# Halving GpSimd's low-part subtraction for each unit of weights

## The chip, the cores and the metric

The program runs on one core of a Trainium2 chip. The metric is the device time of one execution in microseconds. The engines go by the profile's names: PE is TensorE's matmul (PEld its weight load), DVE is VectorE, ACT is ScalarE, POOL is GpSimd, SP is SyncE, from whose queue nearly all transfers are issued.

## The reference

```python
def _attn_ref(q, k, v, tau):                       # q, k, v: (4, 8, 576, 64)
    scores = scale * np.matmul(q, k.transpose(0, 1, 3, 2))
    thresh = np.max(scores, axis=-1, keepdims=True) - tau
    scores = np.where(scores >= thresh, scores, -1000000000.0)
    scores = scores - np.max(scores, axis=-1, keepdims=True)
    attn = np.exp(scores)
    attn = attn / (np.sum(attn, axis=-1, keepdims=True) + 1e-09)
    return np.matmul(attn, v).astype(np.float32)
...
x = attention output as (2304, 512)
h = x @ w_in;  g = h * clip(h + 3, 0, 6) / 6;  x = g @ w_out      # 512 -> 2048 -> 512
h = x @ w_in2; r = max(h, 0); g = r * r;       y = g @ w_out2     # the same sizes
```

Everything is fp32. The kernel writes each fp32 operand of a matmul as a sum of a rounded high part and a low part (the operand minus its high part), and adds three products: high by high, high by low, low by high.

## The kernel before, in words

The 2304 tokens are cut into five blocks of 384, 512, 512, 512 and 384. A block passes through four stages, two for each of the two dense layers (each stage covers half of the 2048 inner columns), and a stage has 16 units: eight that multiply by a 128-column piece of the first matrix, eight that multiply by pieces of the second. A unit is 128 x 512 weights and twelve matmuls (L774, L775, L776, the three products for each of four slices). There are 64 units in a block and 320 in all. The weights of all units are read again for every block.

The order of work is written out by hand in ticks: each engine has its own loop over ticks, and in each tick it does fixed steps in a fixed order. Attention for block 0 fills the first `LEAD` ticks (no units run then); after it, each tick runs one unit on PE, and the attention tiles of the next block are dealt out over the ticks of the current one. Block 4 has no attention beside it.

The path of a unit's weights goes through three engines. SP loads `w_raw` into a ring of `RING = 4` slots. ACT makes the high part `w_hi` (L460), after PE is done with the unit that held the slot. POOL makes the low part `w_lo` (`lower_unit`, L399) as `w_raw - w_hi`; the semaphore `w_lo_ready` tells PE that the unit can start and SP that the slot of `w_raw` can be loaded again. ACT and POOL prepare the unit that is three ahead of PE's.

In each tick POOL does, in this order: `empty_rows` (a difference `above`, L406, that waits for two thresholds from DVE, and `flat`, L411), the low parts of k and q for a later head (L381, L386), `lower_unit`, the low part of v (L393). All wait in one queue, so `lower_unit` stands behind the wait for DVE's threshold.

In each tick DVE does the row maximum `top` (L589) and the threshold `edge` (L594), the low part of the gated activations `g_lo` (L650), the low part of the transposed probabilities `p_lo` (L615, L620), the gating itself `g_raw` (L641, L644), the mask (L601), then `den` and `rinv` (L607, L611) and the low parts of the dense inputs `x_lo` (L633 for the first layer, L671 for the second). Of these, `edge`, `g_lo` and `x_lo` read two operands from SBUF, `den` reads SBUF and writes SBUF, and the others have an operand in PSUM or one tensor operand alone.

PE's unit waits for `w_lo_ready`, for a free PSUM bank, and in the first unit of a stage's half for `x_lo` or `g_lo`:

```python
pe.wait_ge(w_lo_ready, g + 1)
if group >= BANKS and (k < FC or k % 2 == 0):
    pe.wait_ge(bank_free, group - BANKS + 1)
```

Of the kernel before, what the change touches and what calls it, by code (L numbers as in the profile page):

```python
# [6 lines left out]
ALU = mybir.AluOpType  # L7
# [136 lines left out]
def slot_of(tick):  # L144

    g = tick - LEAD
    if not 0 <= g < len(BLOCKS) * SLOTS:
        return None
    return g, g // SLOTS, g // UNITS % STAGES, g % UNITS
# [19 lines left out]
def build(nc, q_in, k_in, v_in, weights, tau, yT):  # L169
    with ExitStack() as ctx:  # L170
        def sb(name, shape, dt=F32):
            return ctx.enter_context(nc.sbuf_tensor(name, shape, dt))
# [42 lines left out]
        w_raw = sb("w_raw", [P, RING, 4, P])  # L215
        w_hi = sb("w_hi", [P, RING, 4, P], F32R)
        w_lo = sb("w_lo", [P, RING, 4, P], F32R)
# [52 lines left out]
        def f32(ap):  # L270
            return ap.bitcast(F32)
# [10 lines left out]
        def q_slots(h):  # L282

            job = JOBS[h // 2]
            first = SPAN - job.length if h % 2 == 0 else REM
            return slice(first, first + job.length)
# [82 lines left out]
        @block.gpsimd  # L369
        def _(pool):  # L370
            nc.gpsimd.memset(ident[:], 0.0).then_inc(ident_zero, 1)
            pool.wait_ge(ident_zero, 1)
            nc.gpsimd.affine_select(out=ident[:], in_=ident[:], compare_op=ALU.not_equal, fill=1.0, base=0,
                                    pattern=[[-1, P]], channel_multiplier=1).then_inc(ident_ready, 1)

            def lower_qk(h):
                if h < 2:
                    return
                x = h % 2
                pool.wait_ge(k_hi_ready, h + 1)  # L380
                nc.gpsimd.tensor_tensor(k_lo[:, x], k_raw[x][:], f32(k_hi[:, x]),  # L381
                                        ALU.subtract).then_inc(k_lo_ready, 1)
                rows = q_st[x][D:P, q_slots(h)]
                pool.wait_ge(q_hi_ready, h + 1)
                pool.wait_ge(k_lo_ready, h - 1)
                nc.gpsimd.tensor_tensor(rows, q_raw[x][D:P, 0:JOBS[h // 2].length], f32(rows),  # L386
                                        ALU.subtract).then_inc(q_lo_ready, 1)
                pool.wait_ge(q_lo_ready, h - 1)

            def lower_v(h):  # L390
                x = h % 2
                pool.wait_ge(v_hi_ready, h + 1)
                nc.gpsimd.tensor_tensor(v_st[:, x, :, v_lo_at[x]], v_raw[x][:], f32(v_st[:, x, :, v_hi_at[x]]),  # L393
                                        ALU.subtract).then_inc(v_lo_ready, 1)

            def lower_unit(unit):
                slot = unit % RING
                pool.wait_ge(w_hi_ready, unit + 1)
                nc.gpsimd.tensor_tensor(w_lo[:, slot], w_raw[:, slot], f32(w_hi[:, slot]),  # L399
                                        ALU.subtract).then_inc(w_lo_ready, 1)  # L400

            def empty_rows(pair):

                cols = slice(2 * pair % PROBS, 2 * pair % PROBS + 2)
                pool.wait_ge(edge_ready, 2 * pair + 2)
                nc.gpsimd.tensor_tensor(above[:, cols], edge[:, cols, 1], top[:, cols],  # L406
                                        ALU.subtract).then_inc(above_ready, 1)
                pool.wait_ge(above_ready, pair + 1)
                if pair >= 2:
                    pool.wait_ge(prob_ready, 2 * pair - 2)  # L410
                nc.gpsimd.tensor_scalar(flat[:, cols], above[:, cols], 0.0, 1.0 / (S + 1e-9), ALU.is_gt,  # L411
                                        ALU.mult).then_inc(flat_ready, 1)

            for tick in range(TICKS):
                if tick < LEAD:
                    if tick == LEAD - 3:
                        for unit in range(3):
                            lower_unit(unit)
                    for h in SPLIT_QK_AT[tick]:
                        lower_qk(h)  # L420
                    for p in (SHARE_AT + [[]] * 1)[tick + 1]:
                        empty_rows(p)
                    for h in SPLIT_V_AT[tick]:
                        lower_v(h)
                else:
                    for p in (SHARE_AT + [[]] * 1)[tick + 1]:
                        empty_rows(p)
                    for h in SPLIT_QK_AT[tick]:
                        lower_qk(h)
                    now = slot_of(tick)  # L430
                    if now and now[0] + 3 < len(BLOCKS) * SLOTS:
                        lower_unit(now[0] + 3)
                    for h in SPLIT_V_AT[tick]:
                        lower_v(h)
# [425 lines left out]
```

## Time and profile before

| | us |
|---|---|
| median of 3 runs | 1158.98 (1158.28 to 1159.07) |
| the profiled execution, its own time | 1161.63 |
| its span, first to last instruction | 1159.8 |
| PE busy in the span | 1086.6 (94%) |
| DVE busy | 802.8 (69%) |
| ACT busy | 783.6 (68%) |
| POOL busy | 670.4 (58%) |

The busy times come from one execution. Those of DVE and POOL include time in which an instruction has begun but makes no progress, so a mean that stands above the shortest of the same shape is to be looked at. A wait is shown as idle time before the instruction that waited, with the engine that ended it.

### The profile page before, as it was taken

How to read it: one execution, taken by the hardware profiler on the slowest of the kernel's cores; microseconds unless marked ns; L12 is line 12 of the kernel's file. 1: busy time of each engine (PE TensorE's matmuls, PEld its weight loads, DVE VectorE, ACT ScalarE, POOL GpSimd, SP SyncE). 2: the span in 40 equal slices, each digit the busy share in tenths (PEclk: the TensorE clock that was granted, in tenths of full speed). 3: DMA queues.
4: the chain of work that ended last, by engine and by line, in shares of the span. 5: the costliest groups of instructions: out<-in, count | busy, mean ns of one | idle time of the engine just before them, and what ended most of it. 6: DMA issues, size and time to landing. Idle time of an engine off the chain costs nothing.

```text
span 1159.8 us, 17479 instructions
## 1 busy us (share of the span) xinstructions
PE 1086.6 (94%) x5776; PEld 961.9 (83%) x5776; DVE 802.8 (69%) x1524; ACT 783.6 (68%) x1370; POOL 670.4 (58%) x658
## 2 busy tenths in 40 slices
PE   3676998899999999999999999999999999999998
PEld 3566898889898888788888788888888888899998
DVE  5886879787858787878486978684757775554433
ACT  4766878677757787767476767684757576555543
POOL 1333667657755676667464756476555654456564
PEclk9866999899999999999999999999999999999999
DMA  4121434433443343344433433344333323344442
GB/s 144 41 61 44 141 121 134 130 96 111 140 146 109 105 120 100 118 125 120 139 112 102 125 110 98 96 135 143 109 105 87 110 70 88 93 134 128 126 127 91
DMA packets 76842, 128.56 MB, mean 111 GB/s; under 512 B 8656, under 2 KB 26064, under 8 KB 76752
## 3 DMA queue, kind: packets, MB, share of 16 engines
q1 hardware_dynamic: 76320, 127.04, 37.5%
q8 instruction: 47, 0.77, 0.3%
q10 hardware_dynamic: 432, 0.39, 0.1%
q14 instruction: 43, 0.35, 0.1%
HBM read 122.68 MB, written 4.72 MB: 110 GB/s over the span
## 4 chain that ended last, share of the span: by engine, by line
PE 73%; DVE 14%; issue 5%; ACT 4%; POOL 3%; DMA 0%; ACTq 0%; POOLq 0%; DVEq 0%
PE bank L774 19%; PE bank L776 19%; PE bank L775 18%; PE scores L744 5%; PE turned L756 4%; PE pv L769 3%; PE pv L768 3%; DVE top L589 2%; DVE p_lo L615 2%; DVE g_lo L650 2%; DVE prob L601 2%; DVE den L607 2%; ACT prob L473 2%; DVE edge L594 1%; POOL w_lo L399 1%
## 5 line engine op out<-in xcount | busy, mean ns | idle before, releaser
L399 POOL TENSOR_TENSOR w_lo<-w_raw,w_hi 128x512 fp32r<-128x512 f32 x320 | 425.6, 1339 | 148.1 <-ACT w_hi L460 143.3
L774 PE MATMUL bank<-x_hi,w_hi 128*128 128x512 f32 (+1 forms) x640 | 240.7, 376 | 9.6 <-DVE x_lo L671 7.4
L774 PE MATMUL bank<-g_hi,w_hi 128*128 128x512 f32 (+1 forms) x640 | 240.0, 375 | 5.6 <-DVE g_lo L650 5.5
L776 PE MATMUL bank<-x_hi,w_lo 128*128 128x512 f32 (+1 forms) x640 | 237.4, 371 | 0.0
L776 PE MATMUL bank<-g_hi,w_lo 128*128 128x512 f32 (+1 forms) x640 | 236.8, 370 | 0.0
L775 PE MATMUL bank<-x_lo,w_hi 128*128 128x512 f32 (+1 forms) x640 | 236.8, 370 | 0.0
L775 PE MATMUL bank<-g_lo,w_hi 128*128 128x512 f32 (+1 forms) x640 | 236.2, 369 | 0.0
L460 ACT ACTIVATE w_hi<-w_raw 128x512 fp32r<-128x512 f32 x320 | 199.7, 626 | 42.0 <-PE bank L776 41.1
L406 POOL TENSOR_TENSOR above<-edge,top 128x2 f32<-128x2 f32 x72 | 25.5, 355 | 295.6 <-DVE edge L594 295.6
L650 DVE TENSOR_TENSOR g_lo<-g_raw,g_hi 128x512 fp32r<-128x512 f32 (+1 forms) x160 | 141.6, 885 | 30.6 <-ACT g_hi L510 30.1
L482 ACT ACTIVATE p_hi<-turned 128x640 fp32r<-128x640 f32 x144 | 100.9, 701 | 88.7 <-PE turned L756 87.8
L589 DVE TENSOR_REDUCE top<-scores 128x1 f32<-128x576 f32 x132 | 99.5, 754 | 85.4 <-PE scores L744 85.1
L466 ACT ACTIVATE prob<-scores,edge 128x576 f32<-128x576 f32 x132 | 97.4, 738 | 73.4 <-DVE edge L594 72.3
L774 PEld LDWEIGHTS bank<-x_hi,w_hi 128*128 128x128 f32 x640 | 121.5, 190 | 25.0 <-DVE x_lo L671 9.3
L774 PEld LDWEIGHTS bank<-g_hi,w_hi 128*128 128x128 f32 x640 | 120.7, 189 | 21.0 <-DVE g_lo L650 8.4
L776 PEld LDWEIGHTS bank<-x_hi,w_lo 128*128 128x128 f32 x640 | 120.9, 189 | 16.0
L601 DVE SCALAR_TENSOR_TENSOR prob<-scores,edge,prob 128x576 f32<-128x576 f32 x132 | 107.4, 814 | 38.2 <-ACT prob L466 37.2
L776 PEld LDWEIGHTS bank<-g_hi,w_lo 128*128 128x128 f32 x640 | 120.4, 188 | 15.9
L775 PEld LDWEIGHTS bank<-x_lo,w_hi 128*128 128x128 f32 x640 | 121.3, 190 | 12.9
L775 PEld LDWEIGHTS bank<-g_lo,w_hi 128*128 128x128 f32 x640 | 120.8, 189 | 12.8
L615 DVE TENSOR_TENSOR p_lo<-turned,p_hi 128x512 fp32r<-128x512 f32 x144 | 98.5, 684 | 45.0 <-ACT p_hi L482 44.6
L473 ACT ACTIVATE prob<-prob,flat,rinv 128x576 f32<-128x576 f32 x144 | 116.7, 860 | 17.2 <-DVE rinv L611 16.7
(66 smaller groups left out, 1832.3 us busy)
## 6 DMA issues: line engine op xcount, KB each, us to landing
w_raw<-weights SPq DMA_DIRECT2D x320, 256.0 KB, 2.8
k_raw<-k_in SPq DMA_DIRECT2D x64, 288.0 KB, 2.8
v_raw<-v_in SPq DMA_DIRECT2D x64, 160.0 KB, 2.2
yT<-y_out SPq DMA_DIRECT2D x12, 256.0 KB, 3.2
q_raw<-q_in SPq DMA_DIRECT2D x14, 192.0 KB, 3.0
q_raw<-q_in SPq DMA_DIRECT2D x16, 160.0 KB, 2.8
q_raw<-q_in SPq DMA_DIRECT2D x16, 128.0 KB, 2.7
q_raw<-q_in SPq DMA_DIRECT2D x16, 96.0 KB, 2.6
```

What stands on the lines that cost most here:

```text
L399: nc.gpsimd.tensor_tensor(w_lo[:, slot], w_raw[:, slot], f32(w_hi[:, slot]), ALU.subtract).then_inc(w_lo_ready, 1)
L460: nc.scalar.activation(w_hi[:, slot], w_raw[:, slot], ACT.Copy).then_inc(w_hi_ready, 1)
L466: nc.scalar.activation(prob[:, t % PROBS].rearrange("p (h s) -> p h s", h=2), scores_of(t), ACT.Exp, bias=edge[:, t % PROBS, 0:1], scale=S ...
L473: nc.scalar.activation(prob[:, i], prob[:, i], ACT.Identity, bias=flat[:, i:i + 1], scale=rinv[:, i:i + 1]).then_inc(prob_ready, 1)
L482: nc.scalar.activation(parts_of(t, p_hi, slice(0, FULL + 1)), turned_as(t, slice(0, P + FULL * P)), ACT.Copy).then_inc(p_hi_ready, 1)
L589: nc.vector.tensor_reduce(top[:, i:i + 1], scores_of(t), AX_XY, ALU.max).then_inc(top_ready, 1)
L601: nc.vector.scalar_tensor_tensor(out=e, in0=scores_of(t), scalar=edge[:, i, 1:2], in1=e, op0=ALU.is_ge, op1=ALU.mult, accum_out=total[:, i ...
L615: nc.vector.tensor_tensor(parts_of(t, p_lo, slice(0, FULL)), turned_as(t, slice(P, P + FULL * P)), f32(parts_of(t, p_hi, slice(1, FULL + 1 ...
L650: nc.vector.tensor_tensor(g_lo[:, k, size], g_raw[:, k % 2, size], f32(g_hi[:, k, size]), ALU.subtract).then_inc(g_lo_ready, 1)
L774: nc.tensor.matmul(out, w_hi[:, slot, i], moving_hi, start=first, stop=False)
L775: nc.tensor.matmul(out, w_hi[:, slot, i], moving_lo, start=False, stop=False)
L776: return nc.tensor.matmul(out, w_lo[:, slot, i], moving_hi, start=False, stop=last)
```

## The change

`lower_unit` issues two subtractions instead of one. The first takes the first two of the four 128-column slices of the unit, the second the other two. The semaphore `w_lo_ready` rises after the second one. There is no wait between the two.

```diff
             def lower_unit(unit):
                 slot = unit % RING
                 pool.wait_ge(w_hi_ready, unit + 1)
-                nc.gpsimd.tensor_tensor(w_lo[:, slot], w_raw[:, slot], f32(w_hi[:, slot]),
+                nc.gpsimd.tensor_tensor(w_lo[:, slot, 0:2], w_raw[:, slot, 0:2], f32(w_hi[:, slot, 0:2]), ALU.subtract)
+                nc.gpsimd.tensor_tensor(w_lo[:, slot, 2:4], w_raw[:, slot, 2:4], f32(w_hi[:, slot, 2:4]),
                                         ALU.subtract).then_inc(w_lo_ready, 1)
```

## Rows read from the trace of the kernel before

**Rows 1.** The page, part 1: busy us, share of the span, instructions of each engine.

```profile
PE 1086.6 (94%) x5776; PEld 961.9 (83%) x5776; DVE 802.8 (69%) x1524; ACT 783.6 (68%) x1370; POOL 670.4 (58%) x658
```

**Rows 2.** Two stretches: length, busy us of PE, PEld, DVE, ACT, POOL, granted clock, DMA.

```profile
107.00:317.00 210.00, 190.06 (x1160) 183.02 (x1159) 164.73 (x325) 159.44 (x292) 140.22 (x141) 0.96 0.41 119
317.00:1160.00 843.00, 832.74 (x4351) 722.53 (x4349) 560.24 (x1014) 555.36 (x968) 498.46 (x464) 1.00 0.39 113
```

**Rows 3.** Waits of the whole run: us in total, times, longest us.

```profile
POOL above L406 <- DVE edge L594: 295.6, 71, 14.2
POOL w_lo L399 <- ACT w_hi L460: 143.3, 123, 4.5
...
PE bank L774 <- POOL w_lo L399: 2.2, 4, 0.8
```

**Rows 4.** DVE's groups by line and shape: busy us, mean ns of one, idle before.

```profile
L650 DVE TENSOR_TENSOR g_lo<-g_raw,g_hi 128x384 fp32r<-128x384 f32 x64 | 59.3, 927 | 20.8 <-ACT g_hi L510 20.6
...
L594 DVE SCALAR_TENSOR_TENSOR edge<-coef,top,shift 128x2 f32<-128x2 f32 x144 | 54.5, 379 | 5.1
L607 DVE TENSOR_SCALAR den<-total 128x2 f32<-128x2 f32 x72 | 46.1, 641 | 2.3
```

**Rows 5.** The same lines one by one: duration ns, min/median/max.

```profile
L650 DVE TENSOR_TENSOR g_lo<-g_raw,g_hi x160: 536/691/1924, 123.3 to 1142.1; 128x512 fp32r<-128x512 f32 x96, 128x384 fp32r<-128x384 f32 x64
L594 DVE SCALAR_TENSOR_TENSOR edge<-coef,top,shift x144: 220/222/1430, 11.4 to 996.2; 128x2 f32<-128x2 f32 x144
L607 DVE TENSOR_SCALAR den<-total x72: 168/522/1465, 17.2 to 999.4; 128x2 f32<-128x2 f32 x72
```

**Rows 6.** POOL's timeline, 173 to 186 us: start us, us, instruction, merged count.

```profile
173.21 1.29 POOL L399 TENSOR_TENSOR w_lo<-w_raw,w_hi 128x512 fp32r<-128x512 f32 x1
174.47 1.61 POOL L399 TENSOR_TENSOR w_lo<-w_raw,w_hi 128x512 fp32r<-128x512 f32 x1
...
181.46 1.28 POOL L399 TENSOR_TENSOR w_lo<-w_raw,w_hi 128x512 fp32r<-128x512 f32 x1
...
183.85 4.16 POOL L399 TENSOR_TENSOR w_lo<-w_raw,w_hi 128x512 fp32r<-128x512 f32 x3
```

**Rows 7.** DVE's timeline in the same stretch.

```profile
173.30 1.62 DVE L650 TENSOR_TENSOR g_lo<-g_raw,g_hi 128x384 fp32r<-128x384 f32 x1
...
181.52 1.63 DVE L650 TENSOR_TENSOR g_lo<-g_raw,g_hi 128x384 fp32r<-128x384 f32 x1
...
184.32 0.85 DVE L594 SCALAR_TENSOR_TENSOR edge<-coef,top,shift 128x2 f32<-128x2 f32 x1
```

**Rows 8.** DVE's timeline: the first and the last instruction held up under L399.

```profile
128.88 1.09 DVE L650 TENSOR_TENSOR g_lo<-g_raw,g_hi 128x384 fp32r<-128x384 f32 x1
...
1142.06 1.02 DVE L650 TENSOR_TENSOR g_lo<-g_raw,g_hi 128x384 fp32r<-128x384 f32 x1 [0.59 <-ACT g_hi L510]
```

**Rows 9.** POOL's three wide subtractions, duration ns, min/median/max.

```profile
L399 POOL TENSOR_TENSOR w_lo<-w_raw,w_hi x320: 1267/1292/1824, 110.9 to 1149.4; 128x512 fp32r<-128x512 f32 x160
L381 POOL TENSOR_TENSOR k_lo<-k_raw,k_hi x62: 1399/1430/1902, 22.7 to 951.1; 128x576 fp32r<-128x576 f32 x62
L393 POOL TENSOR_TENSOR v_st<-v_raw,v_st x64: 857/880/1338, 16.1 to 969.9; 128x320 fp32r<-128x320 f32 x64
```

**Rows 10.** PE's timeline: three of its idle gaps, in brackets, with what ended them.

```profile
128.35 0.44 PE L774 MATMUL bank<-x_hi,w_hi 128*128 128x384 f32 x1 [0.77 <-POOL w_lo L399]
...
186.69 0.27 PE L754 MATMUL turned<-ident,prob 128*64 128x128 f32 x1 [1.54 <-DVE p_hi L620]
...
240.46 0.35 PE L766 MATMUL pv<-p_hi,v_st 128*128 128x192 f32 x1 [1.78 <-DVE p_hi L620]
```

**Rows 11.** One short stretch, columns as in rows 2.

```profile
241.30:244.70 3.40, 3.40 (x14) 3.40 (x14) 2.85 (x8) 2.99 (x7) 1.07 (x1) 0.50 0.31 93
```

**Rows 12.** POOL's timeline: four instructions at the start of the run.

```profile
0.24 0.10 POOL L853 MEMSET const-float32-0.0<- 128x1 f32 x1 [0.24 <-issue]
0.27 0.10 POOL L853 MEMSET const-float32-1.0<- 128x1 f32 x1
```

## The prediction

> **What bounds the kernel now.** The first view is the page's table of engines: PE is busy 94% of the span, POOL 58% [rows 1]. The second is a table of two stretches after the lead, in which units run on PE [rows 2]. From 107 to 317 us PE is busy 190.06 of 210 us, later 832.74 of 843. So PE sets the end, and all that any edit of another engine can return after 107 us is 19.9 + 10.3 = 30.2 us of idle PE, the short tail behind the last matmul included, and what the clock loses: a granted 0.96 over 210 us is 8% of it, 17 us, at 1.2 GHz, worth 8.4 us at 2.4 GHz. Two thirds of the prize lie before 317 us. The lead before 107 us holds no instruction of L399.
>
> The third view is the waits. POOL itself waits 295.6 us for thresholds and 143.3 us for high parts; PE waits for `w_lo` only 4 times, 2.2 us in all [rows 3]. POOL is not short of time. What makes PE wait is mostly DVE's chain of small steps (mask, `den`, `g_lo`, `p_lo`), so the fourth view is DVE's groups, and here is the point of the case. The same `edge` on 128x2 takes 222 ns at the median but 379 in the mean and 1430 at most; `den` takes 168 at least and 641 in the mean; `g_lo` on 384 columns 536 at least and 927 in the mean [rows 4, 5]. These are the DVE instructions with both operands in SBUF, or from SBUF to SBUF. Their excess is 144 x (379 - 222) = 22.6 us, 72 x (641 - 168) = 34.1 us, 64 x (927 - 540) = 24.8 us for this one form of `g_lo`, and so on with the other shapes.
>
> The timelines tell what holds them. A `w_lo` starts at 173.21 and ends at 174.50; a `g_lo` that starts at 173.30 takes 1.62 us and ends at 174.92, 0.42 after it. At 181.46 and 181.52 the same happens again [rows 6, 7]. A DVE instruction of this kind that begins under a POOL subtraction stands still until that is through its inputs. I read each such late instruction (over 40 ns above its undisturbed time) against the POOL instruction it lay under: 176 of them, 107 us; of these 110 lie under L399, 59.6 us, from the `g_lo` at 128.88 to the one at 1142.06 [rows 8]. The rest lies under the low parts of k, q and v, which the change leaves alone.
>
> **The change part by part.** *POOL's work.* No 256-column subtraction stands in the trace. From the medians, 320 columns take 880, 512 take 1292 and 576 take 1430 ns [rows 9]: (1430 - 880) / 256 = 2.15 ns a column and 880 - 688 = 192 ns fixed. Half a unit is then 192 + 550 = 742 ns. Two neighbours overlap by some 30 ns (173.21 + 1.29 against 174.47 [rows 6]), so a unit takes 1.45 us where it took 1.29: +0.15 us. Below, the fixed part might overlap wholly (+0); above, not at all (+0.19). I take 0.15, since the neighbours in the rows overlap by no more. For 320 units that is 48 us, 0 to 61, and it lies in POOL's 439 us of waits [rows 3]. The Trainium skill, GPSIMD Engine Reference, section 2.1 (Instruction dispatch), gives a call inside the cores of tens of cycles as the cost of one more instruction; as an estimate, 10 to 99 cycles at its 1.2 GHz are 8 to 83 ns, half of the row's figure, and POOL's added work would be 3 to 26 us. Nothing below uses that.
>
> Where that cover is gone, POOL is what ends PE's wait: four gaps, the longest 0.77 us [rows 3, 10]. The first two stand at the start of the units, where POOL makes four `w_lo` in a row of work before the second of them: 4 x 0.15 = 0.6. The other two have one `w_lo` ahead: 0.15 each. Sum +0.9 us.
>
> *DVE's stalls.* An instruction that comes in the first half now waits for 742 ns at most in place of 1292: it is let go 0.55 us earlier, or at once if less was left. One that comes in the second half waits 0.15 longer, for the second half ends later. Of the 110, 73 come in the first and 37 in the second part. With nothing else moved that is some 34 us less of stall. What of it reaches PE is read from the gaps, each followed back along the chain that ended last.
>
> In full for one: the gap of 1.54 us before 186.69 [rows 10]. Behind it stand `g_lo` at 181.52, held by the `w_lo` of 181.46, and `edge` at 184.32, held by the first `w_lo` of the three from 183.85 [rows 6, 7]. The `g_lo` is let go 0.55 earlier. The `edge` then comes 0.55 earlier, under the low part of v, which ends at about 184.05 for its own second-half delay: `edge` ends at 184.07 where it ended at 185.17. Both together: 1.1 us. Six more gaps have the same pattern, one late DVE instruction under L399 on the chain: before the matmuls at 225.61 (0.57, `x_lo`), 240.46 (0.43, `g_lo`; the `den` ahead of it comes in a second half), 257.8 and 261.5 together (0.55, `edge`), 412.0 (0.39, `edge`), 452.8 (0.56, `x_lo`) and 647.1 (0.45, `edge`). Sum 4.05 us. All other gaps stand behind k, q or v, or behind ACT, and get nothing. The 32 stalls from 1027 us on get nothing either: PE is busy without a pause there. Two further stalls in second halves lie on chains: +0.3.
>
> *The clock.* The gap of 1.78 us before 240.46 was followed by a stretch from 241.3 to 244.7 at a granted 0.50, which is 1.2 GHz [rows 10, 11]; the gap of 1.54 before 186.69 was followed by none. The 1.78 becomes 1.35. I take it that this stretch stays at 2.4 GHz: 3.4 / 2 = 1.7 us back. Bounds: 0 (it falls all the same) and 5.1 (two more such stretches, behind gaps that shrink).
>
> *What is late next.* A DVE instruction that gets in between the halves pushes the second half back by its reading time, up to 0.5 us. Before, it pushed back the POOL instruction after: the second `w_lo` of rows 6 took 1.61 where 1.29 is the median [rows 6, 9]. So POOL as a whole loses nothing by it, only this unit's `w_lo` is later, and PE is three units behind. SP's load of the slot waits for the same semaphore, 0.15 to 0.65 us later in a ring of four.
>
> *Sum*: -4.05 - 1.7 + 0.9 + 0.3 = -4.55 us. The profiled execution has a span of 1159.8 and a time of 1161.63, 2.65 above the median 1158.98; the sum of differences is put on the median: 1158.98 - 4.55 = 1154.4.
>
> **The rivals.** *The two halves are one for DVE: no change.* If the second half takes hold before DVE gets in, no stall shrinks. For it: between any two neighbours of before a wait stands in the program, and between the halves none; the only neighbours without one, the fills at the start, begin 30 ns apart while they take 100 [rows 12]. Against it: the two `w_lo` of rows 6 had long met their waits and lie as close as POOL runs, and still `g_lo` got in after the first, and the second was 0.3 us longer for it. Its time: 1158.98 + 0.9 = 1159.9, or 1159.0 if the work overlaps wholly. The Trainium skill, same page and section, speaks for this rival: a core starts on the next POOL instruction as soon as its own share of the last is done, whether or not the others are. By that rule there need be no moment at which all cores are off the port, and the time would be the 1159.9 of this rival. Chance 0.15.
>
> *Let go sooner, but PE gains nothing.* The seven chains have another branch almost as late (ACT's exponent, a bank not free, k's low part next on POOL). For it: more stall lies under k, q and v than is recovered. Against: in each of the seven the stalled instruction itself is on the chain. Time: -4.55 turns into -1 or so, 1158. Chance 0.13.
>
> *POOL becomes the last releaser: slower.* Place: the bursts after `empty_rows`, where up to four units are made one behind the other. Price: the 0.9 us above, and up to 0.5 us at each of the four gaps where DVE gets in between the halves of a unit that PE waits for: 0.9 + 2.0 = 2.9, and 1.0 at the units next in closeness, together 3.9. It decides from where DVE's recovery on the path is below 1.6 us; at nothing recovered the time is 1162.9. For it: POOL's lateness goes straight to PE in four places. Against: 439 us of waits on POOL. Chance 0.12.
>
> *More than forecast.* When `edge` or `den` comes out sooner it slips ahead of a k instruction that held it up to 1.4 us before; two or three of those and two more clock stretches give -10: 1149. Chance 0.10.
>
> **How the numbers follow.** Forecast 0.50 (1154.4, by itself 1151.5 to 1157). A change of under 0.2%, 2.3 us, is about what a measurement of this kernel cannot tell from none. Faster: 0.50 + 0.10 = 0.60. Within: 0.15 + 0.13 = 0.28. Slower: 0.12. The range goes from 1149.5, near the end of the larger gain, to 1160.3, which takes in the rival without change and its upper bound; outside are the slower case and about half of the larger gain.
>
> **What would show it.** POOL: 640 instructions of about 0.74 us in place of 320, busy time up by 30 to 60. DVE: mean of `g_lo`, `edge` and `den` down, the longest under L399 near 0.75 over the undisturbed time, and `g_lo` or `edge` ending between two halves. PE: the gap before 186.7 well below 1 us, none at 0.50 behind the one at 238. If instead late `g_lo` of 1.6 us remain under two halves, the first rival holds; if `w_lo` ends PE's waits more than 4 times for over 4 us, the third. Wrong from the start would be the column price, if a half takes 0.9 us.

## The result and the profile after

The change makes the kernel faster: 1147.26 us in the median (1144.71 to 1147.92) against 1158.77 (before, now of four runs), a ratio of 0.9897 with a 95% interval of 0.9880 to 0.9914. That is 11.5 us, where 4.55 were forecast, and it lies below the range. The two profiled executions are further apart than the medians, since that of before is itself 2.9 us above its median: 1147.20 against 1161.63, spans 1145.4 and 1159.8. The account by traces below is made of this pair.

The page's table of engines, after (columns as in [rows 1]):

```profile
PE 1078.5 (94%) x5776; PEld 955.1 (83%) x5776; DVE 766.3 (67%) x1524; ACT 784.5 (68%) x1370; POOL 733.3 (64%) x978
```

DVE lost 36.5 us of busy time with the same 1524 instructions. POOL gained 62.9 us in 320 more instructions. PE lost 8.1 us of busy time with the same matmuls; the table of the experiments will show that this goes with the granted clock. The table by stretches, after (columns as in [rows 2]; the first row answers to the first of [rows 2]; the second goes from the start of the first unit to the end of the last matmul):

```profile
107.00:317.00 210.00, 195.87 (x1226) 189.32 (x1226) 159.22 (x332) 163.77 (x300) 158.25 (x211) 0.99 0.44 129
...
114.20:1142.46 1028.26, 1008.64 (x5485) 893.08 (x5484) 685.37 (x1333) 712.13 (x1253) 697.82 (x919) 1.00 0.39 117
```

The same stretch before, from its first unit to its last matmul:

```profile
114.59:1156.89 1042.30, 1017.02 (x5485) 900.07 (x5484) 721.85 (x1333) 711.21 (x1253) 635.00 (x602) 0.99 0.40 115
```

Length minus busy time is PE's idle time behind the first unit: 25.28 us before, 19.62 after. The busy time of the same matmuls went from 1017.02 to 1008.64 us. So the 14.4 us between the spans are 5.7 us of gaps, 8.4 us of clock and 0.4 us of lead.

POOL's two halves one by one, after (duration ns, min/median/max; compare the first of [rows 9]):

```profile
L399 POOL TENSOR_TENSOR w_lo<-w_raw,w_hi x320: 716/740/1279, 110.5 to 1134.9; 128x256 fp32r<-128x256 f32 x160
...
L400 POOL TENSOR_TENSOR w_lo<-w_raw,w_hi x320: 722/742/1272, 111.2 to 1135.6; 128x256 fp32r<-128x256 f32 x160
```

And DVE's groups, after (compare [rows 4]):

```profile
L651 DVE TENSOR_TENSOR g_lo<-g_raw,g_hi 128x512 fp32r<-128x512 f32 x96 | 84.4, 880 | 10.0 <-ACT g_hi L511 9.5
L595 DVE SCALAR_TENSOR_TENSOR edge<-coef,top,shift 128x2 f32<-128x2 f32 x144 | 46.7, 324 | 5.1
L651 DVE TENSOR_TENSOR g_lo<-g_raw,g_hi 128x384 fp32r<-128x384 f32 x64 | 42.7, 668 | 20.5 <-ACT g_hi L511 20.0
L608 DVE TENSOR_SCALAR den<-total 128x2 f32<-128x2 f32 x72 | 29.5, 409 | 2.3
```

`g_lo` on 384 columns went from 927 to 668 ns in the mean, `edge` from 379 to 324, `den` from 641 to 409. `g_lo` on 512 columns did not improve (857 ns in the mean before, 880 now). Counted one by one as in the prediction, DVE stood still for 65.5 us where it was 107: 29.7 us under `w_lo` (59.6 before) and 20.9 under `k_lo` (31.8 before, with the instruction of `k_lo` unchanged).

The stretch that the prediction worked out in full, after, POOL and then DVE:

```profile
181.08 0.74 POOL L399 TENSOR_TENSOR w_lo<-w_raw,w_hi 128x256 fp32r<-128x256 f32 x1
181.78 1.04 POOL L400 TENSOR_TENSOR w_lo<-w_raw,w_hi 128x256 fp32r<-128x256 f32 x1
182.79 0.87 POOL L393 TENSOR_TENSOR v_st<-v_raw,v_st 128x320 fp32r<-128x320 f32 x1
```

```profile
181.15 1.09 DVE L651 TENSOR_TENSOR g_lo<-g_raw,g_hi 128x384 fp32r<-128x384 f32 x1
...
183.41 0.27 DVE L595 SCALAR_TENSOR_TENSOR edge<-coef,top,shift 128x2 f32<-128x2 f32 x1
```

The `g_lo` begins under the first half, gets in between the two, and ends at 182.24, 0.42 us behind the first half's end; the second half takes 1.04 us for it. Its 1.63 us of before [rows 7] are 1.09 now. The `edge` went from 0.85 to 0.27. And PE's transposes follow without a gap, where 1.54 us stood before [rows 10]; two other matmuls still wait. PE's timeline, after:

```profile
185.19 0.27 PE L755 MATMUL turned<-ident,prob 128*64 128x128 f32 x1
...
221.52 0.44 PE L775 MATMUL bank<-x_hi,w_hi 128*128 128x384 f32 x1 [2.40 <-DVE x_lo L672]
...
233.46 0.36 PE L767 MATMUL pv<-p_hi,v_st 128*128 128x192 f32 x1 [1.37 <-DVE p_hi L621]
```

The waits of the whole run, after (compare [rows 3]):

```profile
POOL above L407 <- DVE edge L595: 266.8, 71, 13.6
POOL w_lo L399 <- ACT w_hi L461: 100.3, 106, 4.5
...
PE bank L775 <- POOL w_lo L400: 3.4, 4, 1.2
```

POOL's longer work came out of its waits (439 us before, 367 now), and PE's four waits for it grew from 2.2 to 3.4 us.

### The profile page after: what moved, and what is told of

Same layout as the page of the kernel before. It is cut to its first block, busy times and chain, and to the rows that moved or that the text cites. A ratio compares the mean times of both kernels' runs of the same rounds, so it can differ in the third digit from the quotient of the medians.

```text
span 1145.4 us, 17799 instructions
## 1 busy us (share of the span) xinstructions
PE 1078.5 (94%) x5776; PEld 955.1 (83%) x5776; DVE 766.3 (67%) x1524; ACT 784.5 (68%) x1370; POOL 733.3 (64%) x978
## 4 chain that ended last, share of the span: by engine, by line
PE 76%; DVE 10%; POOL 5%; issue 5%; ACT 3%; DMA 0%; ACTq 0%; POOLq 0%; DVEq 0%
PE bank L775 20%; PE bank L777 19%; PE bank L776 19%; PE scores L745 5%; PE turned L757 5%; PE pv L769 3%; PE pv L770 3%; DVE top L590 2%; POOL w_lo L399 2%; POOL w_lo L400 2%; PE turned L755 1%; ACT prob L474 1%; DVE p_lo L616 1%; DVE prob L602 1%; DVE g_lo L651 1%
## 5 line engine op out<-in xcount | busy, mean ns | idle before, releaser
L399 POOL TENSOR_TENSOR w_lo<-w_raw,w_hi 128x256 fp32r<-128x256 f32 x320 | 248.5, 776 | 104.8 <-ACT w_hi L461 100.3
L400 POOL TENSOR_TENSOR w_lo<-w_raw,w_hi 128x256 fp32r<-128x256 f32 x320 | 258.9, 809 | 0.0
L651 DVE TENSOR_TENSOR g_lo<-g_raw,g_hi 128x512 fp32r<-128x512 f32 (+1 forms) x160 | 127.2, 795 | 30.4 <-ACT g_hi L511 29.5
```

Of the source, the lines that this page charges most:

```text
L399: nc.gpsimd.tensor_tensor(w_lo[:, slot, 0:2], w_raw[:, slot, 0:2], f32(w_hi[:, slot, 0:2]), ALU.subtract)
L400: nc.gpsimd.tensor_tensor(w_lo[:, slot, 2:4], w_raw[:, slot, 2:4], f32(w_hi[:, slot, 2:4]), ALU.subtract).then_inc(w_lo_ready, 1)
L651: nc.vector.tensor_tensor(g_lo[:, k, size], g_raw[:, k % 2, size], f32(g_hi[:, k, size]), ALU.subtract).then_inc(g_lo_ready, 1)
```

## The experiments

Two theories went in. **A**: the time comes from DVE being let go between two POOL instructions; what counts is how long one POOL instruction is. **B**: it comes from the shift of POOL's work by about 0.15 us a unit, which moves gaps and clock stretches about, and the length of a POOL instruction does not matter.

Each ratio of e1 to e11 is to runs of before on the same chip, whose medians were 1158.22 (e1 to e4), 1158.27 (e5 to e8) and 1158.79 us (e9 to e11). "First unit" is the start of the first unit's matmul in the profiled execution; idle and busy are PE's from there to the last matmul, read as above; held is DVE's time at a stand under `w_lo` and under all of POOL, counted one by one as in the prediction.

| run | median us | ratio (95%) | first unit | idle | busy | held under `w_lo` / all |
|---|---|---|---|---|---|---|
| before | 1158.77 | | 114.59 | 25.28 | 1017.02 | 59.6 / 107 |
| the change | 1147.26 | 0.9897 (0.9880 to 0.9914) | 114.20 | 19.62 | 1008.64 | 29.7 / 65.5 |
| the change again (e10) | 1146.07 | 0.9887 (0.9871 to 0.9903) | 112.81 | 19.92 | 1008.37 | 29.0 / 65.0 |
| late, not split (e1) | 1155.95 | 0.9977 (0.9962 to 0.9992) | 112.50 | 25.44 | 1013.21 | 58.4 / 94.0 |
| quarters (e2) | 1145.17 | 0.9889 (0.9869 to 0.9910) | 111.15 | 18.95 | 1010.35 | 30.6 / 57.9 |
| halves in units 0 to 63 (e3) | 1147.17 | 0.9903 (0.9882 to 0.9924) | 111.43 | 20.55 | 1010.58 | 59.0 / 95.8 |
| halves in units 64 to 319 (e4) | 1158.28 | 1.0007 (0.9995 to 1.0019) | 114.53 | 25.95 | 1016.28 | 30.5 / 73.7 |
| halves of units and k (e5) | 1142.13 | 0.9859 (0.9845 to 0.9872) | 114.34 | 17.13 | 1007.95 | 29.3 / 59.3 |
| halves of k alone (e6) | 1148.12 | 0.9910 (0.9895 to 0.9924) | 111.19 | 20.30 | 1011.90 | 60.7 / 92.9 |
| no low part of units (e7) | 1137.79 | 0.9820 (0.9806 to 0.9833) | 110.71 | 12.86 | 1008.40 | 2.3 / 44.6 |
| six units spared (e8) | 1145.70 | 0.9888 (0.9874 to 0.9901) | 111.83 | 18.85 | 1010.55 | 29.8 / 65.8 |
| units, k, v split, six spared (e9) | 1140.21 | 0.9837 (0.9822 to 0.9852) | 110.81 | 16.00 | 1008.70 | 30.8 / 56.0 |
| units, k split, six spared (e11) | 1143.19 | 0.9863 (0.9847 to 0.9878) | 113.78 | 17.28 | 1008.16 | 30.7 / 60.6 |

The busy time is 1008 us wherever hardly any stretch was granted 1.2 GHz behind the first unit; what stands above that is the clock's share. The first unit's start varies by 4 us between executions, over a part of the program that is nearly the same in all, so it says nothing of a kernel.

**Late, but not split (e1).** The rival of shift by itself:

```diff
-                nc.gpsimd.tensor_tensor(w_lo[:, slot], w_raw[:, slot], f32(w_hi[:, slot]),
+                nc.gpsimd.tensor_tensor(w_lo[:, slot], w_raw[:, slot], f32(w_hi[:, slot]), ALU.subtract)
+                nc.gpsimd.tensor_tensor(spare[:, slot], w_raw[:, slot, 3, 0:2], f32(w_hi[:, slot, 3, 0:2]),
                                         ALU.subtract).then_inc(w_lo_ready, 1)
```

> The subtraction of a unit stays whole (512 columns), and a second POOL instruction of 128x2 behind it makes the unit's low part as late as the halves do (about +0.15 us a unit, some 45 us of POOL in all). Theory A (the gain comes from DVE being let go between two halves): nothing is gained, 1158.8 to 1160.5 us, DVE's time held under w_lo stays near 60 us, PE's waits for w_lo grow from 2.2 to about 3.3 us. Theory B (the gain comes from the shift of POOL's work against the other engines, which moves gaps and clock stretches about): most of the gain is here too, 1147 to 1153 us, with the stalls as long as before.

1155.95 us: a fifth of the gain, and the interval stays below 1. PE's waits and DVE's groups in this run:

```profile
PE bank L776 <- POOL spare L401: 3.4, 4, 1.2
```

```profile
L652 DVE TENSOR_TENSOR g_lo<-g_raw,g_hi 128x384 fp32r<-128x384 f32 x64 | 58.0, 906 | 20.9 <-ACT g_hi L512 20.5
...
L609 DVE TENSOR_SCALAR den<-total 128x2 f32<-128x2 f32 x72 | 31.2, 433 | 2.3
```

The lateness for PE is just that of the change (3.4 us in four waits), `g_lo` is held about as long as before (906 against 927 ns), and PE's idle time is 25.44 us, nothing gained in the sum. The split itself, from this run to the change, takes the idle time from 25.44 to 19.62 us; so the net 5.7 us of gaps are not the shift. But the sum hides that the shift moves single gaps, both ways. Two of the large ones, before and then in e1:

```profile
225.61 0.69 PE L774 MATMUL bank<-x_hi,w_hi 128*128 128x384 f32 x1 [4.01 <-DVE x_lo L671]
...
314.76 0.44 PE L774 MATMUL bank<-g_hi,w_hi 128*128 128x384 f32 x1 [2.72 <-DVE g_lo L650]
```

```profile
222.92 0.69 PE L776 MATMUL bank<-x_hi,w_hi 128*128 128x384 f32 x1 [2.98 <-DVE x_lo L673]
...
311.28 0.45 PE L776 MATMUL bank<-g_hi,w_hi 128*128 128x384 f32 x1 [2.07 <-DVE g_lo L652]
```

Up to this last matmul the gaps fell by 1.5 us in e1 (18.0 to 16.6), the 1.2 us more of waits for POOL included; behind it they grew by 1.6 (7.3 to 8.9). The shift does two things more. `den` fell from 641 to 433 ns, since it meets POOL's instructions at other moments: it is held for 12.0 us under `k_lo` (18.1 before), 4.3 under `w_lo` (10.1) and 1.9 under v (5.1). And the busy time of the profiled execution fell by 3.8 us: two of the slow clock stretches, those at 316 and 692 us, were not there. B holds for 2.3 us of the medians. How much of them is the clock stays open, since the profiled execution of before had more slow stretches than most.

**Where the halves count (e3, e4).** Halves for a part of the units:

```diff
+                if unit < 64:        # e3; "unit >= 64" in e4
+                    the two halves of the change
+                else:
                     the whole subtraction of before
```

> Halves only for the 64 units of the first block, whole subtractions for the other 256. Theory A with the account of the two traces (before 317 us idle PE fell by about 7 us and 13.6 us at 1.2 GHz went, worth 6.8): nearly all of the gain, 1146 to 1150 us. Theory B: the shift lasts a fifth of the run; a part of the gain, 1150 to 1157.

> Whole subtractions for the first block's 64 units, halves for the other 256. Theory A: the gaps behind 317 us gave nothing in the trace of the change (7.1 us idle before, 8.0 after) and one clock stretch of 1.7 us: 1156 to 1159.5 us, though most of the stalls under w_lo are shortened here. Theory B: four fifths of the shift, most of the gain: 1148 to 1153.

Halves in the first 64 of 320 units give all of the gain, 1147.17 us; halves in the other 256 give none, 1158.28. And yet it is e4 that has DVE's held time under `w_lo` halved (30.5 us) and e3 that has it untouched (59.0). A fifth of the split instructions, and hardly any of the shortened stalls in number, carry the whole: those in the stretch where PE waits most for DVE. B in the form that the time goes with the number of shifted units falls here; that it is not the shift of the first 64 units alone is shown by e1, not by this pair. e4's gaps and clock stretches are those of before to a tenth of a microsecond up to 317 us. Behind it 7.3 us of gaps stand in before and 8.0 in e4: some went (0.37 us before 481.1, 0.45 before 647.1), others grew by more (none to 0.46 before 521.4, 0.11 to 1.04 before 761.7), and nothing was left in the sum.

The sum of held time is no measure of the gain. Counted for the stretch from the first unit to the matmul of 314.8 us, the time under `w_lo` fell only from 10.6 us in 19 stalls to 9.5 in 26 (e3), while that under `k_lo`, whose instruction is as before, fell from 9.8 to 2.0. With the shift alone (e1) it was 13.5 under `w_lo` and 3.1 under `k_lo`. So a part of the gain comes by way of k: DVE, let go earlier, and POOL, later, meet there no more. How the 5.7 us divide between the shorter stalls under `w_lo` on PE's chains and this change of order is not shown.

**Shorter still (e2).** Four pieces of 128 columns:

```diff
+                for i in range(3):
+                    nc.gpsimd.tensor_tensor(w_lo[:, slot, i], w_raw[:, slot, i], f32(w_hi[:, slot, i]), ALU.subtract)
+                nc.gpsimd.tensor_tensor(w_lo[:, slot, 3], w_raw[:, slot, 3], f32(w_hi[:, slot, 3]),
                                         ALU.subtract).then_inc(w_lo_ready, 1)
```

> Four subtractions of 128 columns for a unit, about 0.47 us each, POOL +0.45 us a unit against one. Theory A: a stall under w_lo lasts at most 0.35 us or so, their sum falls from 30 to about 15 us, but PE's four waits for w_lo grow by some 1.8 us against the halves: 1145 to 1149 us, about as the halves. Theory B: the shift is three times that of the halves, and there is no reason for a time near theirs: anywhere from 1147 to 1160.

1145.17 us, at the lower edge of A's range; not to be told from the halves by their intervals. The longest stall under `w_lo` fell from 0.62 to 0.40 us, but the sum stayed at 30.6 where A had expected about 15: 162 stalls in place of 96, with POOL at work more of the time. PE's waits for POOL:

```profile
PE bank L776 <- POOL w_lo L401: 5.7, 6, 1.6
```

They took 2.3 us more than with halves. Here the cost that the prediction set beside the gain begins to eat it.

**k split (e6, e5).** k's low part in two halves of 288 columns, without and with the change:

```diff
-                nc.gpsimd.tensor_tensor(k_lo[:, x], k_raw[x][:], f32(k_hi[:, x]),
+                nc.gpsimd.tensor_tensor(k_lo[:, x, 0:HALF], k_raw[x][:, 0:HALF], f32(k_hi[:, x, 0:HALF]), ALU.subtract)
+                nc.gpsimd.tensor_tensor(k_lo[:, x, HALF:S], k_raw[x][:, HALF:S], f32(k_hi[:, x, HALF:S]),
                                         ALU.subtract).then_inc(k_lo_ready, 1)
```

> The kernel before, with k's low part alone in two halves; the units' subtractions stay whole. Theory A: of the 31.8 us held under k_lo about half goes, 60 us under w_lo stay; gaps that stood behind k shrink by 2 to 4 us and a clock stretch or two may go with them: 1151 to 1156.5 us. Theory B: the shift is 9 us of POOL in 62 places, a fifth of the change's: 1156 to 1159.

> The halves of the change, and k's low part (576 columns) in two halves of 288 as well. Theory A (DVE is let go between two POOL instructions, wherever they stand): DVE's time under k_lo, 20.9 us in the trace of the change, falls to some 10, POOL gets 62 x 0.15 = 9 us more; gaps behind k (before 452.8, 662, 691) shrink: 1142 to 1146.5 us, a little below the change. Theory B (only a shift): 1145 to 1150, with no order to it.

k alone gives 1148.12 us, faster than either theory said, though with only 62 more instructions. Its trace shows which gaps it took. PE's timeline of e6:

```profile
182.74 0.27 PE L755 MATMUL turned<-ident,prob 128*64 128x128 f32 x1 [1.54 <-DVE p_hi L621]
...
233.92 0.35 PE L767 MATMUL pv<-p_hi,v_st 128*128 128x192 f32 x1 [1.78 <-DVE p_hi L621]
```

The two gaps whose chains run through `w_lo` stand as before, 1.54 and 1.78 [rows 10]; two behind k shrank (before 662.4 us from 0.84 to 0.22, before 466.1 from 0.85 to 0.23). With the halves of the change it is the other way about: 1.54 to none, 1.78 to 1.37, and 0.84 and 0.85 still 0.84 and 0.99. The one before 662.4, in before, in e6 and after the change:

```profile
662.44 0.50 PE L774 MATMUL bank<-g_hi,w_hi 128*128 128x512 f32 x1 [0.84 <-DVE g_lo L650]
```

```profile
650.47 0.50 PE L775 MATMUL bank<-g_hi,w_hi 128*128 128x512 f32 x1 [0.22 <-DVE g_lo L651]
```

```profile
650.04 0.50 PE L775 MATMUL bank<-g_hi,w_hi 128*128 128x512 f32 x1 [0.84 <-DVE g_lo L651]
```

So these four gaps go with the split that their chain runs through, which is theory A. Not all sort so cleanly: the gap before 225.61 fell by 1.2 us with k split alone, by 1.0 with the shift alone (e1) and by 1.6 with the change. My size for e6 was off in the same place as in the prediction: 5.0 us of gaps were expected to be 2 to 4, and 5.1 us of clock came on top. Together (e5) they give 1142.13, with 17.13 us idle.

**The ceiling (e7).** The low part of the units is left out, POOL fills it with zeros:

```diff
-                nc.gpsimd.tensor_tensor(w_lo[:, slot], w_raw[:, slot], f32(w_hi[:, slot]),
-                                        ALU.subtract).then_inc(w_lo_ready, 1)
+                nc.gpsimd.memset(f32(w_lo[:, slot]), 0.0).then_inc(w_lo_ready, 1)
```

> The low part of every unit is left out: POOL fills it with zeros, which reads nothing from SBUF. This is the ceiling of theory A for the units: no stall under w_lo is left, and POOL has its hands free. 1137 to 1144 us; PE's waits for w_lo gone, DVE's held time 30 to 40 us, all of it under k, q and v. If the time stays at 1145 or above, DVE's stalls under w_lo were no longer worth anything beyond the halves.

1137.79 us, 12.86 us idle, no wait of PE for POOL; DVE is held for 44.6 us, where 30 to 40 were expected. Of the 12.4 us of gaps that the units' subtraction costs in all, stalls and lateness, the halves take 5.7.

**Sparing six units (e8, e11), and v split too (e9).** Units 3 to 6, 21 and 50 keep the whole subtraction; in e11 k is split as well, in e9 k, and v in 192 and 128 columns:

```diff
+                if unit not in (3, 4, 5, 6, 21, 50):
+                    the two halves of the change
+                else:
                     the whole subtraction of before
...
-                nc.gpsimd.tensor_tensor(v_st[:, x, :, v_lo_at[x]], v_raw[x][:], f32(v_st[:, x, :, v_hi_at[x]]),
+                nc.gpsimd.tensor_tensor(v_st[:, x, 0:3, v_lo_at[x]], v_raw[x][:, 0:3], f32(v_st[:, x, 0:3, v_hi_at[x]]),
+                                        ALU.subtract)
+                nc.gpsimd.tensor_tensor(v_st[:, x, 3:FULL + 1, v_lo_at[x]], v_raw[x][:, 3:FULL + 1],
+                                        f32(v_st[:, x, 3:FULL + 1, v_hi_at[x]]), ALU.subtract).then_inc(v_lo_ready, 1)
```

> The halves of the change, but the six units that POOL delivers last before PE needs them (3 to 6, 21 and 50) are made whole as before. Theory A: PE's waits for w_lo go back from 3.4 to about 2.3 us, and unit 21 gives back a stall of 0.55 us: 1145.5 to 1148 us, not to be told from the change by its time, but by its gaps. Theory B: the same, with the gaps anywhere.

> Halves of the units and of k, but the six units that POOL delivers last whole as before. Theory A: PE's waits for w_lo go from 3.8 to some 2.4 us, unit 21 gives 0.5 to 1 us back as a stall: gaps behind the first unit 16.5 to 17.5 us against 17.1, 1141 to 1143.5 us, the same as without sparing.

> As the kernel before this one in the list, and v's low part (320 columns) in pieces of 192 and 128. Theory A: DVE's time under v, about 10 us, falls to 5; POOL gets 64 x 0.15 = 9 us more, and the gap behind g_lo or x_lo under v (before 465) shrinks: gaps 15.5 to 17 us, 1140 to 1143 us. If POOL's added work counts more than the stall: 1143 to 1145.

Sparing takes PE's waits for `w_lo` from 3.4 to 2.0 us (e8), and unit 21 gives back a gap of 0.96 us. It is worth nothing that can be measured: 18.85 us idle against 19.62, and with k split 17.28 against 17.13. With v split too the kernel takes 1140.21 us, 16.00 us idle, 0.9837 of before (0.9822 to 0.9852): by the medians the fastest version of the study that computes all of the reference.

**The change again (e10).**

> The change itself once more, on the same chip as the next two. Theory A and theory B alike: 1146 to 1148.5 us. What it tells is the account of a second profile: PE's gaps behind the first unit should again be near 19.6 us, since they follow from the stalls; the time at 1.2 GHz may differ from the 0.5 us of the first profile, and then it is the part that varies from one execution to the next.

1146.07 us, and the gaps come out the same: 19.92 us against 19.62.

## Why the prediction was wrong

The sign, the place and the way that a held DVE instruction is let go were right; two terms of the sum were too small, the clock and the gaps that were to get nothing. The gain was 2.5 times the forecast, and the time fell out of the range on the far side.

**Right.** A DVE instruction that was held gets in between two halves (the `g_lo` at 181.15). Half a unit takes POOL 740 and 742 ns at the median against 742 forecast; in busy time it is 0.20 us a unit (62.9 us, just above the 61 of the upper bound), since some halves now wait for DVE. Held time under `w_lo` fell by 29.9 us, forecast 34. POOL's lateness cost PE 1.2 us, forecast 0.9. The gaps that count lie before 317 us (e3, e4). The first rival (the halves are one) falls with the same `g_lo`; the Trainium skill, GPSIMD Engine Reference, section 2.1, on which it leaned, may be right about the cores, but in this trace DVE found its moment between two neighbours with no wait between them. The rival of POOL as the last releaser is there to be seen, at 1.2 us with halves and 3.5 with quarters.

**Wrong, first step: the clock.** "I take it that this stretch stays at 2.4 GHz: 1.7 us back", with 5.1 as the upper bound. The pair of traces shows 8.4 us: all four slow stretches behind the first unit went, not one, and the one from 224.2 us lasted 6.8 us, twice the 3.4 that the bound reckons with. In the executions that were timed it is less, since that of before which was profiled had more of them than most (a mean granted clock of 0.973, where most others had 0.978); 11.5 us less 5.7 leaves some 5 to 6 us for the clock and the lead before the first unit together. The working looked at each gap by itself and asked whether it would fall below one that had gone without a slow stretch. The traces do not bear that out. PE's timeline before and then after, the same gap:

```profile
691.06 0.50 PE L774 MATMUL bank<-x_hi,w_hi 128*128 128x512 f32 x1 [1.86 <-DVE x_lo L671]
```

```profile
678.66 0.50 PE L775 MATMUL bank<-x_hi,w_hi 128*128 128x512 f32 x1 [1.86 <-DVE x_lo L672]
```

and the stretches around them, before and after:

```profile
689.20:696.40 7.20, 5.34 (x23) 4.85 (x24) 4.53 (x10) 3.82 (x8) 2.09 (x3) 0.76 0.32 104
```

```profile
676.80:684.00 7.20, 5.34 (x32) 4.63 (x32) 4.53 (x10) 4.35 (x9) 2.23 (x4) 1.00 0.37 102
```

PE is idle for 1.86 us in both, and the granted clock is 0.76 in one and 1.00 in the other. In e4, whose timeline is that of before up to there, it fell again; in e2, e3, e7 and e8, with gaps of 1.86, it did not. In the thirteen profiles the five longest gaps behind the first unit (4.01, 4.01, 2.98, 2.89 and 2.83 us) all came with a slow stretch, in the gap or just behind it; none of up to 1.4 us did, and of those between some did. So gaps near 2 us should have been priced with a chance of their clock stretch each, and the bound with all four: 8.7 us (17.5 us at half speed). What decides between is not settled here.

**Wrong, second step: "All other gaps stand behind k, q or v, or behind ACT, and get nothing."** Four of them gave 3.6 us: those before 152.5 (0.41 to none), 200.5 (1.10 to 0.09), 314.8 (2.72 to 0.91) and 481.1 (0.37 to none). The one before 314.8 is the clearest. POOL and DVE before, then POOL and DVE after:

```profile
304.82 2.94 POOL L399 TENSOR_TENSOR w_lo<-w_raw,w_hi 128x512 fp32r<-128x512 f32 x2
...
312.63 1.40 POOL L381 TENSOR_TENSOR k_lo<-k_raw,k_hi 128x576 fp32r<-128x576 f32 x1
```

```profile
306.63 1.55 DVE L650 TENSOR_TENSOR g_lo<-g_raw,g_hi 128x384 fp32r<-128x384 f32 x1
...
313.01 1.05 DVE L607 TENSOR_SCALAR den<-total 128x2 f32<-128x2 f32 x1
```

```profile
296.79 1.05 POOL L399 TENSOR_TENSOR w_lo<-w_raw,w_hi 128x256 fp32r<-128x256 f32 x1
...
302.20 1.42 POOL L381 TENSOR_TENSOR k_lo<-k_raw,k_hi 128x576 fp32r<-128x576 f32 x1
```

```profile
296.66 0.58 DVE L651 TENSOR_TENSOR g_lo<-g_raw,g_hi 128x384 fp32r<-128x384 f32 x1
...
302.17 0.17 DVE L608 TENSOR_SCALAR den<-total 128x2 f32<-128x2 f32 x1
```

The `g_lo` now comes 0.13 us ahead of the half that would have held it and loses nothing; the `den` comes 0.03 us ahead of k, which held it for 0.88 us before. Both got in front because POOL is later and DVE earlier than before; the shift alone (e1) took 0.65 of this gap's 1.81 us. The prediction left POOL's order against DVE as it was. The rival "more than forecast" named this, at a chance of 0.10.

**The seven gaps, by their own numbers.** Forecast and measured: 186.69 1.1 and 1.54; 225.61 0.57 and 1.61; 240.46 0.43 and 0.41; 257.8 and 261.5 together 0.55 and 0.23; 647.1 0.45 and 0.41; but 412.0 and 452.8, forecast to give 0.39 and 0.56, grew by 0.24 and 0.18. Sum 3.8 for 4.05: right by the sum, one by one only in part. Some of that is luck: 1.0 of the 1.61 before 225.61 came in e1 from the shift alone, and the two losses made up for the two gains above forecast. With the 3.6 us of the four other gaps, less 1.2 us of waits for POOL and 0.5 us by which the remaining gaps grew, this is the 5.7 us.

## What to carry to other kernels

Look for small DVE instructions with a wide spread of durations (here 128x2, 0.22 us at the median and 1.43 at most), lay them against POOL's timeline, and see whether they end with a POOL instruction: then the length of one POOL instruction is a latency of DVE. In this kernel cutting it into pieces paid in the stretch where PE waits most for DVE (e3), and not behind it (e4). Cut the pieces no finer than the producer can afford: quarters brought 2.3 us more of waits for POOL than halves. And price a gap of some 2 us on PE with the clock that it may cost, at its full bound, before calling a range narrow.

## What the runs showed of the hardware

POOL filling 512 columns with zeros holds up `den`, but not `g_lo`. In e7, POOL and DVE at 458 and at 605 us:

```profile
458.37 0.53 POOL L399 MEMSET w_lo<- 128x512 f32 x1
...
605.47 0.53 POOL L399 MEMSET w_lo<- 128x512 f32 x1 [0.65 <-ACT w_hi L459]
```

```profile
458.50 0.69 DVE L649 TENSOR_TENSOR g_lo<-g_raw,g_hi 128x512 fp32r<-128x512 f32 x1
...
605.58 0.44 DVE L606 TENSOR_SCALAR den<-total 128x2 f32<-128x2 f32 x1
```

The subtraction with two SBUF inputs takes its undisturbed 0.69 us beside the fill; `den`, with one tensor read from SBUF and written there, takes 0.44 instead of 0.17 and ends 0.02 us behind it. In the whole run 14 `g_lo` begin under a fill and take 0.54 to 0.69 us, as undisturbed; 11 `den` do, and all end 0.02 to 0.08 us behind the fill. That agrees with the Trainium skill, SBUF — State Buffer, section Who interferes with whom: a DVE instruction with two SBUF inputs contends with a GpSimd instruction that reads SBUF, not with one that only writes it, while a DVE instruction in a two-port mode contends with GpSimd without that exception. Whether `den` runs in such a mode no run here shows.
